# Attention and two expert layers on one core: the order in the first sinks step, the place of a table read, and the lengths of block 0's steps

### Which function is being tuned?

```python
# attention: B, H, S, D = 4, 8, 768, 64; window of 128 keys and 4 sinks
keep = is_sink | in_window
scores = np.where(keep, scale * np.matmul(q, k.transpose(0, 1, 3, 2)), -1e9)
a = softmax(scores)
x = np.matmul(a, v)                        # then (3072 tokens, 512)
# first layer, d_ff = 2048
h = np.maximum(x @ w_in, 0.0)
x = h * h @ w_out
# second layer: 8 experts, each token goes to one, F = 1024
logits = x @ w_gate
e_idx = np.argmax(logits, axis=1)
for e in range(E):
    mask = e_idx == e
    h = np.maximum(x[mask] @ w1[e], 0.0)
    out[mask] = gate_w[mask, None] * eom[mask, e, None] * (h @ w2[e])
```

### What was edited?

Three places change. In the first sinks step of a block (`ends` 0) TensorE does the unit's values first and then both sinks' products; before, the first sinks' product stood ahead of the values. The SP engine reads the table entry of expert 0 between the issue of the pad row and the wait for it, and GpSimd stores the first tile's rows before it writes the other experts' pad rows instead of after. And block 0 takes its first chunks as (0), (1), (2, 3) instead of (0, 1), (2), (3); with a first step of one chunk its third scores stand in their usual place and not behind a second up product.

```diff
--- before.py
+++ after.py
@@ -90,7 +90,7 @@
 def hidden_steps(first):
 
     if first:
-        return [(0, 1), (2,), (3,)] + [(j, j + 1) for j in range(4, NJ, 2)]
+        return [(0,), (1,)] + [(j, j + 1) for j in range(2, NJ, 2)]
     return [(j, j + 1) for j in range(0, NJ, 2)]
 
 
@@ -487,6 +487,7 @@
 
             sp.wait_ge(table_ready, 1)
             pad(sp, 0, pad_first)
+            n, first = expert_table(sp, 0)
             sp.wait_ge(pad_first, 16)
             sp.wait_ge(row_out, 16 * QB * NB)
 
@@ -494,7 +495,6 @@
                 sp.wait_ge(xg_free, first + i + 1)
                 sp.dma_start(xg[:, :], rows_dram[bass.ds(e * REGION + i * P, P), :]).then_inc(xg_in, 16)
 
-            n, first = expert_table(sp, 0)
             with sp.Fori(0, n) as i:
                 sp.wait_ge(xg_free, first + i + 1)
                 sp.dma_start(xg[:, :], rows_dram[bass.ds((i + EARLY) * P, P), :]).then_inc(xg_in, 16)
@@ -675,9 +675,9 @@
                     in_=yrow[:, :], in_offset=None, bounds_check=N - 1, oob_is_err=False).then_inc(y_stored, 16)
 
             pool.wait_ge(table_ready, 1)
+            store_y(0)
             for e in range(1, E):
                 pad(pool, e, pad_out)
-            store_y(0)
             pool.wait_ge(row_out, 16 * QB * NB)
             load_weights(2)
             for s in range(1, EARLY):
@@ -895,7 +895,7 @@
                         mlp_down(t, js[0] - 1)
                     elif lead:
                         mlp_down(t - 1, NJ - 1)
-                    late = lead == 0 and i == 0
+                    late = lead == 0 and i == 0 and len(js) > 1
                     if more and not late:
                         scores(n + 1, 2, after)
                     if ends == 0:
@@ -924,13 +924,16 @@
                         elif i > 1:
                             pe.wait_ge(logit_copied, QB * (t - 1) + i - 1)
                         transpose_rows(t - 1, i - 1)
-                    if ends in (0, 1):
+                    if ends == 1:
                         pe.wait_ge(relu_done, NJ * t + js[0] + 1)
-                        sink_values(t + 1, 2 * ends, up[0])
+                        sink_values(t + 1, 2, up[0])
                     if n == H:
                         values_head(n, tb)
                     elif att:
                         values(n, first)
+                    if ends == 0:
+                        pe.wait_ge(relu_done, NJ * t + js[0] + 1)
+                        sink_values(t + 1, 0, up[0])
                     if ends in (0, 1):
                         pe.wait_ge(relu_done, NJ * t + js[1] + 1)
                         sink_values(t + 1, 2 * ends + 1, up[1])
```

### Where does the old version spend its time?

The page is one execution under the profiler, slowest core; times in us unless marked ns, Lnnn a source line. Parts: engine busy times, 40 slices in busy tenths (PEclk is TensorE's granted clock), DMA queues, the critical chain, the costliest instruction groups (busy, mean ns, idle before and its releaser), DMA issues.

```text
span 1098.7 us, 18093 instructions
## 1 busy us (share of the span) xinstructions
PE 1077.3 (98%) x5820; PEld 934.6 (85%) x5821; DVE 688.2 (63%) x1608; ACT 546.3 (50%) x1304; POOL 284.4 (26%) x448
## 2 busy tenths in 40 slices
PE   7989999999999999999999999999999999999998
PEld 5879899999989889989989989987788887788886
DVE  5788877876877876787786763655646222834222
ACT  5667664655564665465556443443645222733222
POOL 4623232423332332242333230104122000310010
PEclk9999999999999999999999999999999999999999
DMA  8434212221312131222131104325765111821110
GB/s 207 127 127 156 71 49 67 83 66 45 92 56 65 55 95 45 75 73 66 45 104 44 50 30 172 113 70 204 259 229 191 47 39 41 287 85 39 48 36 32
DMA packets 43914, 103.94 MB, mean 95 GB/s; under 512 B 10303, under 2 KB 17343, under 8 KB 43841
## 3 DMA queue, kind: packets, MB, share of 16 engines
q1 hardware_dynamic: 29184, 52.38, 16.3%
q0 software_dynamic: 11632, 39.62, 9.9%
q10 hardware_dynamic: 3024, 11.01, 3.2%
HBM read 87.75 MB, written 16.29 MB: 95 GB/s over the span
## 4 chain that ended last, share of the span: by engine, by line
PE 91%; DVE 5%; ACT 1%; DMA 1%; issue 1%; SPq 0%; POOL 0%; DVEq 0%; ACTq 0%; POOLq 0%
PE triple L791 23%; PE triple L805 23%; PE triple L1006 14%; PE triple L983 13%; PE double L715 3%; PE triple L762 3%; PE double L993 2%; PE triple L750 2%; PE double L820 2%; PE triple L727 1%; PE triple L961 1%; PE triple L993 1%; PE double L813 1%; DVE wset L1327 1%; PE double L741 1%
## 5 line engine op out<-in xcount | busy, mean ns | idle before, releaser
L791 PE MATMUL triple<-xthi,wset 128*128 128x384 f32 x1024 | 289.5, 342 | 0.7 <-DVE xtlo L1415 0.5
L805 PE MATMUL triple<-wset,h2hi 128*128 128x512 f32 x768 | 249.0, 406 | 0.0
L791 PEld LDWEIGHTS triple<-xthi,wset 128*128 128x128 f32 x1024 | 188.2, 188 | 6.0 <-DVE xtlo L1415 3.3
L1006 PE MATMUL triple<-wset,eht 128*128 128x512 f32 x672 | 175.0, 402 | 0.0
L791 PE MATMUL triple<-xtlo,wset 128*128 128x384 f32 x512 | 173.2, 338 | 0.0
L983 PE MATMUL triple<-wset,ext 128*128 128x512 f32 x672 | 166.6, 397 | 0.0
L805 PEld LDWEIGHTS triple<-wset,h2hi 128*128 128x128 f32 x768 | 137.7, 190 | 22.9
L1134 ACT ACTIVATE r<-triple 128x384 f32<-128x384 f32 x128 | 62.3, 486 | 183.9 <-PE triple L791 183.7
L805 PE MATMUL triple<-wset,h2lo 128*128 128x512 f32 x384 | 152.2, 396 | 0.0
L983 PEld LDWEIGHTS triple<-wset,ext 128*128 128x128 f32 x672 | 124.1, 188 | 25.6
L1006 PEld LDWEIGHTS triple<-wset,eht 128*128 128x128 f32 x672 | 122.0, 189 | 25.3 <-issue 0.5
(11 more groups left out here) (194 smaller groups left out, 1628.6 us busy)
## 6 DMA issues: line engine op xcount, KB each, us to landing
raw_qk<-qk SPq DMA_DIRECT2D x55, 454.0 KB, 3.3
stage<-w_exp POOLq DMA_DIRECT2D x48, 512.0 KB, 5.6
xg<-expert_rows SPq DMA_DIRECT2D x29, 257.0 KB, 2.7
raw_v<-v SPq DMA_DIRECT2D x55, 128.0 KB, 2.3
mlp_stage<-w_mlp ACTq DMA_DIRECT2D x13, 512.0 KB, 4.0
stage<-w_exp SPq DMA_DIRECT2D x8, 512.0 KB, 6.6
stage<-w_exp ACTq DMA_DIRECT2D x8, 512.0 KB, 3.7
raw_vs<-vs SPq DMA_DIRECT2D x8, 256.0 KB, 3.0
```

The source lines that it names most:

```text
L791: mm = pe.matmul(up[j % 2][:, 0:BT], w_in[:, a, j // 2, c, P * (j % 2):P * (j % 2) + P], xt[par][b][:, c, :], start=c == 0 and (a, b) == P ...
L805: mm = pe.matmul(acc[q][:, :], h2[a][:, j % 2, P * q:P * q + P], w_out[:, b, j, :], start=j == 0 and (a, b) == PASSES[0], stop=j == NJ - 1 ...
L1006: mm = pe.matmul(yps[:, :], eht[a][:, P * c:P * c + P], w2[par][:, b, c, :], start=c == 0 and (a, b) == PASSES[0], stop=c == FC - 1 and (a ...
```

### How long did it take before?

| | before |
| --- | --- |
| time, median of 3 runs | 1100.84 us (1100.43 to 1104.41) |
| time of the profiled execution | 1100.15 us |
| its span | 1098.7 us |
| PE busy | 1077.3 us, 98% |
| PEld busy | 934.6 us, 85% |
| DVE busy | 688.2 us, 63% |
| ACT busy | 546.3 us, 50% |
| POOL busy | 284.4 us, 26% |
| chain that ended last | PE 91%, DVE 5%, ACT 1% |

### What did the forecast say?

The prediction took the kernel as bound by PE, 98% busy. Table read 1.4, sinks step 0.5 and block 0 1.0 summed to 2.9 us off 1100.84, about 1098.0 us, range 1095.8 to 1100.8.

### Faster or slower?

Run time stayed within half a per cent, up by 0.33%.

| | before | after |
| --- | --- | --- |
| time, median | 1102.04 us (7 runs, 1100.43 to 1104.41) | 1105.86 us (7 runs, 1103.41 to 1107.15) |
| ratio to before | | 1.0033, 95% interval 1.0022 to 1.0045 |
| profiled execution, its span | 1100.15, 1098.7 us | 1103.41, 1101.9 us |
| PE busy | 1077.3 us | 1079.3 us |
| TensorE waits for a tile's rows (xg) | 1.5 us, once | 3.9 us, once |

The kernel became slower by about 3.6 us (the ratio; the medians are 3.8 us apart). It was gaining until 760 us and lost all of it, and more, in the next 20.

A forecast was written before the change was run, and what follows sets the result against it.

The forecast's parts named there:

- The early store only moves idle POOL work: GpSimd's first-tile store, moved ahead of the pad rows: claimed to shift only idle POOL work, with no term in the sum.
- The table read gives 1.4 us: Next tile's rows, issued 4.36 us after the pad row: reading table values during its flight saves 1.4 of PE's 1.46 us wait.
- Block 0 hands on about 1.0 us: Block 0, steps one, one, two: about 2 us regained, of which VectorE, pacing steps 4 to 6, hands on about 1 us.
- The wait of 2.21 us for kl: Block 0 at 69.04: PE's wait after a short step with two weight pieces, claimed to go once that step is long.
- the 0.83 clock of 65 to 75 us: Block 0: granted clock around the kl wait; removing that wait and this slow clock was to regain about 2 us.
- Three new waits: Block 0, steps 0 and 1: new PE waits of about 2, 1 and 2 us, which could bring a low clock into step 2.
- POOL's cut: Block 0: step 0 lacks a down product to cover it; step 1 still meets the cut PE gets at 55.34, after POOL's constants.
- The sinks step gives 0.5 us: First sinks step: values fill a 0.35 us gap, relu limits the second product's gain to 0.15; about 0.5 us over seven blocks.
- The way to slower: Block 0: new waits bring the low clock into long step 2, costing some 4 us, ending near 1102; slower by over 0.5%: 0.03.

### Why was the prediction wrong?

A time of 1098.0 us was forecast, 2.9 below before; measured were 1105.86 against 1102.04, a ratio of 1.0033 (1.0022 to 1.0045). The main cause is the first tile's store, which the change puts ahead of GpSimd's seven pad rows: what waits for the last of these, or is issued behind it, comes too late for TensorE. Moved alone it makes the kernel before 4.2 us slower (1.0038); taken back out of the changed kernel it leaves one 2.2 us faster than before (0.9980).

**"The early store only moves idle POOL work": the step that failed.** The forecast put this term at nothing. GpSimd was idle in busy time, but its issue order was a chain. The store has to wait for VectorE's result and takes 1.27 us, so the last pad row goes out 11.35 us behind expert 0's pad row instead of 9.14. The load of the fourth tile's rows (128 rows, expert 1's first) waits for all seven pad rows and was issued 16.17 us behind expert 0's instead of 13.99. It then shares the DMA engines with eight weight pieces of 512 KB and needed 7.7 us to land, 6.7 before. Before, these rows had landed 0.8 us ahead of TensorE. Now it came 3.1 us sooner and they landed 1.6 us later, so it waited 3.91 us, and then ran at a granted clock of 0.59 for 6.4 us, which cost 2.5 us more: 6.4 us lost against 3.2 in hand. The Trainium skill, page "DMA: Bandwidth & Descriptors", section "Issuing engines are not separate DMA queues", says that transfers started by the scalar, sync or gpsimd engine run on the same 16 DMA engines and interleave. The trace agrees: the sync engine's load of 257 KB took 7.7 us in GpSimd's burst of weights, with the shortest such load of that stage at 2.6.

**There is a second wait behind the first.** The second tile's store is issued right behind those weights on GpSimd's queue and lands 11.5 us later (766.79 to 778.28); the first tile's lands in 3.7 and the third's in 2.2. VectorE waits for it before it goes on. Before the change this wait (3.21 us of VectorE) was harmless, because TensorE was late enough. With expert 1's pad row on a semaphore of its own, so that the load came in time, TensorE waited 3.76 us for VectorE instead, and the kernel still took 1104.17 us, 1.0023 of before. With the second store moved ahead of the weights and the load left late, 1105.14 us. With both, 1099.28 us, 0.9976. The same page of the Trainium skill, in "Two DMAs through the same engine are not ordered", says that within one queue of one DMA engine descriptors start in order. The traces fit that: behind the weights the store lands after 11.5 us, ahead of them within 3.0.

**"The table read gives 1.4 us": nearly right as a local gain, wrong as a term of the sum.** The third tile's load was issued 2.94 us behind the pad row instead of 4.36, and TensorE's wait of 1.46 us for it vanished. In the other traces the gain is nearer 1 us: the load goes out 3.3 to 3.6 us behind the pad row in four more kernels with the early read, 4.1 and 4.7 in two without, and in one of the four 0.63 us of the wait are left. And the gain only brings TensorE sooner to the next two landings. The kernel with the blocks' changes and the table read took 0.9980 of before, and that with the blocks' changes alone 0.9975; the parts of their profiled spans behind the second tile's transposes are 351.9 and 352.1 us. Of 1.4 us about 0.2 are left. With the blocks' changes alone TensorE waited 0.88 us at the third tile; with the read besides that wait is gone, and 0.19 us at the fourth tile and 0.5 us more on VectorE behind it have come in its place. The forecast read one wait and did not ask how much slack the next transfers had.

**"Block 0 hands on about 1.0 us": the size was right, the cause of one wait was not.** The transposes of the fifth step start at 80.86 instead of 82.23, a gain of 1.37 us, of which 0.43 were there before block 0 began (39.78 against 40.21): 0.94 us. The same stretch is 41.0 to 41.1 us long in all six profiled kernels with the new steps and 41.9 and 42.0 in the two with the old ones.

```profile
40.21 0.42 PE L791 MATMUL triple<-xthi,wset 128*128 128x384 f32 x1 [0.53 <-DVE xtlo L1415]
...
82.23 0.55 PE L750 MATMUL triple<-ident,sc 128*128 128x128 f32 x3
```

```profile
39.78 0.42 PE L791 MATMUL triple<-xthi,wset 128*128 128x384 f32 x1 [0.53 <-DVE xtlo L1418]
...
80.86 0.54 PE L750 MATMUL triple<-ident,sc 128*128 128x128 f32 x3
```

The wait of 2.21 us for kl and the 0.83 clock of 65 to 75 us went, as forecast. Three new waits were forecast, of about 2, 1 and 2 us; they measured 1.51, 0.54 and 1.05. The first, at 44.45, had another cause than the two that were named (POOL's cut and kl): the third scores wait for ScalarE's exponential. The clock did drop, to 0.81 in 40 to 49 us, where it was 1.00 before.

**"The sinks step gives 0.5 us": somewhat too much.** The forecast's own figure of 0.15 us per block would give 1.05 us over seven blocks and not the 0.5 that went into its sum. Between the first sinks step of block 0 and that of block 6 the lead grew from 1.37 us (116.40 to 115.03) to 1.60 (643.24 to 641.64). That is 0.2 us over six blocks, and 0.2 to 0.3 in the five other kernels with the new order. As was said, ScalarE's relu takes over as the limit: in block 0 the wait for it grew from 0.37 to 0.74 us. In the traces both changes of the blocks thus give 1.2 us, of 1.5 forecast. Both alone gave 0.9975 of before (0.9964 to 0.9987), which is 2.75 us with 1.5 in the interval; what the traces don't account for in it stays open. TensorE begins block 0 anywhere between 39.8 and 42.8 us in the eight profiled executions, in a part of the program that no change touches.

**The way to slower was named in the wrong place.** It was to be a low clock in block 0, ending near 1102. That low clock came, at 40 to 49 us, and with the blocks' changes alone the kernel is still faster. The loss came from a wait of 3.91 us at 770 us that the forecast had not seen, and only in part (2.5 us) from the low clock behind it.

### What carries over to other kernels?

Before you move one issue ahead of others on an engine with little busy time, follow what waits for the last of them, and what is issued behind them on the same queue: here 2.2 us of delay on GpSimd became 6.4 us of TensorE. Where an upstream part gets faster, list the landings that TensorE meets next with their slack; a wait that shows as zero may be 0.8 us from being real, as it was here, and a second one may stand right behind it, so that removing either alone shows nothing. Put small stores that something waits for ahead of a bulk load on one queue, and give a load that needs one pad row a semaphore for that row; here each of the two bought about 1 us or less and both together 6.

### What did the runs show of the hardware?

- A low clock follows waits of this length and adds to them. After 3.91 us without a matmul the granted clock was 0.59 over 6.4 us; after 3.76 us, in the kernel with the own pad row, 0.50 over 5.5 us (784.5 to 790), that is half of full rate. Four transposes took 1.11 us in the first of these stretches instead of 0.60. The Trainium skill, page "TensorE: Matmul & The Clock Gate", section "What's actually happening", gives 1.2 and 2.4 GHz as the two states; the rows agree.

```profile
784.50:790.00 5.50, 5.47 (x17) 4.42 (x18) 3.20 (x4) 0.60 (x1) 1.70 (x3) 0.50 0.61 172
```

- A small indirect store issued right behind eight pieces of 512 KB on GpSimd's queue landed after 11.1 to 12.4 us, and within 3.0 us when it was issued ahead of them, while the DMA engines moved some 410 GB/s.
- At the start of the program six matmuls of the scores take 2.5 us, later 1.36. The switch from one to the other came between 21 and 23 us in seven of the eight profiled executions and at 28 us in the eighth, that of before with the store alone moved, which begins block 0 2.6 us later than before; the rows' granted clock is 1.00 in both. The runs of the kernel before fall into two groups (23 of 35 at 1099.6 to 1101.5 us, 12 at 1102.6 to 1104.4). A late switch of this kind would make such a gap, but no profile of the upper group was taken, so that is not shown.
- The execution with the late start had a granted clock of 0.76 at 744 to 751 us, where that of before had full clock, and lost 1.0 us there. What set it off is open. Single spans of this kernel are therefore compared stage by stage.
